# GpSimd's splits of two weight matrices put into other stretches of a fused attention and MLP kernel

### Which function is being tuned?

```
q_bits, k_bits = (q @ proj > 0), (k @ proj > 0)        # 6 bits, a bucket number each
attn = softmax(where(q_bucket == k_bucket, q @ k.T / 8, -1e9))
x = attn @ v                                            # heads side by side: [2, 768, 512]

x_prev = x shifted by one position
xk, xr = mu_k * x + (1 - mu_k) * x_prev, mu_r * x + (1 - mu_r) * x_prev
x = sigmoid(xr @ w_r) * (relu(xk @ w_k) ** 2 @ w_v)     # w_v: 1024 x 512, "the second dense weights"

h = relu(x @ w_in); u, v = h[..., :512], h[..., 512:]   # w_in: 512 x 1024, "the gating weights"
out = (u * (w_spatial @ normalise(v) + b_spatial)) @ w_out
```

### Which lines change?

Six slices of w_v are split after GpSimd has scaled the output of head 13 (step h = 15 of its loop), the other two after that of head 14 (h = 16). The split of w_in waits until the first group of tokens has ended all of its 16 products. No operation is added or taken away.

```diff
+VALUE_SLICES = 6
...
+            def value_weights(c):
+
+                split(wv_hi[:, c, :], wv_lo[:, c, :], wv_raw[:, c, :], wv_split, 2 * c)
...
             for h in range(n_heads + 2):
...
                 if 0 <= h - FIRST_WEIGHTS < WEIGHT_PARTS:
                     weight_columns(h - FIRST_WEIGHTS)
-            pool.wait_ge(wv_loaded, 16)
-            pool.wait_ge(pv_done, TILES)
-            for c in range(FT):
-                split(wv_hi[:, c, :], wv_lo[:, c, :], wv_raw[:, c, :], wv_split, 2 * c)
+                if h == n_heads - 1:
+                    pool.wait_ge(wv_loaded, 16)
+                    pool.wait_ge(st_ready, T * h + 1)
+                    for c in range(VALUE_SLICES):
+                        value_weights(c)
+                if h == n_heads:
+                    pool.wait_ge(pv_done, T * (n_heads - 1))
+                    for c in range(VALUE_SLICES, FT):
+                        value_weights(c)
+
             pool.wait_ge(wi_loaded, 16)
+            pool.wait_ge(group_ready, MIX_GROUPS)
             for c in range(KT):
                 split(wi_hi[:, c, :], wi_lo[:, c, :], wi_raw[:, c, :], wi_split, 2 * c)
```

More of the change, by code:

```diff
@@ L419, in weight_columns, with split @@
                 pool.wait_ge(wa_split, w + 1)
+            def split(hi, lo, raw, done, count):
+                pool.tensor_scalar(hi, raw, 1.0, 1.0, ALU.mult, ALU.mult).then_inc(done, 1)
+                pool.wait_ge(done, count + 1)
+                pool.tensor_tensor(lo, raw, hi.bitcast(F32), ALU.subtract).then_inc(done, 1)
+                pool.wait_ge(done, count + 2)
+            def value_weights(c):
+                split(wv_hi[:, c, :], wv_lo[:, c, :], wv_raw[:, c, :], wv_split, 2 * c)
             pool.wait_ge(set_up, SET_UP)
```

### What did one profiled run look like?

How to read it: one execution, slowest core, us unless ns; L and a number is a source line. 1 busy time by engine, 2 the same in 40 slices (tenths; PEclk the granted TensorE clock), 3 DMA queues, 4 the chain that set the end, 5 groups by cost and what they waited for, 6 DMA issues and landing times.

```text
span 587.2 us, 9231 instructions
## 1 busy us (share of the span) xinstructions
PE 554.3 (94%) x3200; PEld 518.8 (88%) x3200; DVE 367.8 (63%) x624; ACT 334.0 (57%) x682; POOL 244.5 (42%) x223
## 2 busy tenths in 40 slices
PE   2899999999999999979998999999999999999997
PEld 1699989898999899859998999999988999889996
DVE  3588888888888888988987364354013464034440
ACT  2799989899999899776527454444102411224112
POOL 3735396766676672336990000000499280000000
PEclk9999999999999999999999999999999999999999
DMA  7979966666666754114000000000420000200002
GB/s 193 304 184 291 155 132 151 144 149 149 149 149 148 150 122 109 28 28 146 26 2 0 0 0 0 0 0 1 170 91 2 0 2 19 89 1 0 1 15 94
DMA packets 34216, 49.79 MB, mean 85 GB/s; under 512 B 16000, under 2 KB 18432, under 8 KB 34176
## 3 DMA queue, kind: packets, MB, share of 16 engines
q1 hardware_dynamic: 33504, 48.37, 33.0%
q10 hardware_dynamic: 672, 0.92, 0.6%
HBM read 24.06 MB, written 3.19 MB: 46 GB/s over the span
## 4 chain that ended last, share of the span: by engine, by line
PE 65%; DVE 11%; DMA 8%; ACT 6%; issue 6%; SPq 2%; POOL 0%; ACTq 0%; DVEq 0%; POOLq 0%
PE st L590 22%; PE turn L590 14%; DMA recip_rows<-recips 6%; PE st L536 6%; PE turn L547 6%; PE o_ps L562 6%; PE o_ps L590 5%; PE m_ps L590 5%; DVE turned_lo L870 2%; PE m_ps L515 2%; DVE xm_lo L905 2%; ACT prob L704 2%; DVE row_min L864 2%; ACT turned_hi L711 2%; DVE shifted L900 2%
## 5 line engine op out<-in xcount | busy, mean ns | idle before, releaser
L864 DVE TENSOR_REDUCE row_min<-st 128x1 f32<-128x768 f32 x96 | 91.4, 952 | 26.8 <-PE st L536 26.7
L870 DVE TENSOR_TENSOR turned_lo<-turn,turned_hi 128x384 fp32r<-128x384 f32 x192 | 97.5, 549 | 8.4 <-ACT turned_hi L711 8.1
L711 ACT ACTIVATE turned_hi<-turn 128x384 fp32r<-128x384 f32 x192 | 84.1, 489 | 17.2 <-PE turn L547 15.1
L704 ACT ACTIVATE prob<-st,row_min 128x768 f32<-128x768 f32 x96 | 86.8, 904 | 11.8 <-DVE row_min L864 10.7
L547 PE MATMUL turn<-ident,prob 128*128 128x128 f32 x576 | 81.8, 277 | 2.0 <-DVE turned_lo L870 1.9
L562 PE MATMUL o_ps<-turned_hi,v_pair 128*128 128x384 f32 x192 | 73.6, 383 | 8.0 <-DVE o_sb L879 7.3
L547 PEld LDWEIGHTS turn<-ident,prob 128*128 128x128 f32 x576 | 65.2, 140 | 14.0 <-issue 8.0
L562 PE MATMUL o_ps<-turned_lo,v_pair 128*128 128x384 f32 x192 | 64.5, 336 | 0.0
L443 POOL TENSOR_SCALAR x_hi<-x_t 128x384 fp32r<-128x384 f32 x16 | 9.2, 577 | 121.5 <-PE st L590 109.4
L536 PE MATMUL st<-xk,xq 128*128 128x384 f32 x192 | 50.6, 344 | 3.6 <-DMA yk<-part_lo 2.6
L407 POOL TENSOR_TENSOR x_t<-o_sb,recip_b 64x768 f32<-64x768 f32 x16 | 29.8, 1861 | 51.1 <-DMA recip_b<-recip_rows 50.9
(11 more groups left out here) (216 smaller groups left out, 1386.4 us busy)
## 6 DMA issues: line engine op xcount, KB each, us to landing
raw<-in_q_t SPq DMA_DIRECT2D x16, 192.0 KB, 4.6
raw<-in_k_t SPq DMA_DIRECT2D x16, 192.0 KB, 4.8
xk<-part_hi SPq DMA_DIRECT2D x16, 192.0 KB
xq<-part_hi SPq DMA_DIRECT2D x16, 192.0 KB
yq<-part_lo SPq DMA_DIRECT2D x16, 192.0 KB
v_raw<-in_v SPq DMA_DIRECT2D x16, 192.0 KB, 4.9
o_moved<-o_sb SPq DMA_DIRECT2D x16, 192.0 KB
recip_b<-recip_rows SPq DMA_DIRECT2D x16, 192.0 KB, 4.9
```

Of the source, the lines that this page charges most:

```text
L704: act.activation(prob[:, g % T, :].rearrange("p (c k) -> p c k", c=2), st[g % 2][:, :, 0:HALF], ACT.Exp, scale=-1.0, bias=row_min[:, t:t + ...
L711: act.activation(turned_hi[:, u % 3, n * HALF:(n + 1) * HALF], turn[n][:, 0:HALF], ACT.Copy).then_inc(hi_done, 1)
L864: dve.tensor_reduce(row_min[:, g % T:g % T + 1], st[g % 2][:, :, 0:HALF], AX_XY, ALU.min).then_inc(min_done, 1)
L870: dve.tensor_tensor(turned_lo[:, u % 3, cols], turn[n][:, 0:HALF], turned_hi[:, u % 3, cols].bitcast(F32), ALU.subtract).then_inc(lo_done, 1)
```

### How long did it take before?

| | |
|---|---|
| time, median of 3 runs | 592.0 us (591.54 to 594.76) |
| the profiled execution: its time, its span | 588.98 us, 587.2 us |
| TensorE matmul (PE) busy | 554.3 us, 94% |
| VectorE (DVE) busy | 367.8 us, 63% |
| ScalarE (ACT) busy | 334.0 us, 57% |
| GpSimd (POOL) busy | 244.5 us, 42% |
| the chain that ended last | PE 65%, DVE 11%, DMA 8%, ACT 6%, issue 6% |

### What happened to the run time?

Run time went down by 0.5%.

The changed kernel takes 588.4 us (median of 20 runs, 586.8 to 594.62), the kernel before 591.99 us (20 runs, 588.78 to 595.51): a ratio of 0.995, 95% interval 0.9927 to 0.9974, so some 3.0 us (1.5 to 4.3) less. The ratio is estimated from the single runs; it is not the quotient of the two medians, which differ by 3.6 us. Timed a second time it was 588.31 us (12 runs) against 590.79 us (17 runs), a ratio of 0.9972 (0.9948 to 0.9996), some 1.7 us. It is a small gain that both comparisons show. The profiled execution took 587.58 us, span 585.8 us (before 588.98 and 587.2 us).

A forecast was written before the change was run, and what follows sets the result against it. The prediction took TensorE to set the pace where the change acts. A gain of 4.3 us in group 0 less 3 us at the attention's end gave about -1.3 us of 592.0: 590.7 us, range 587.3 to 594.2.

The forecast's parts named there:

- Group 0 took 4.8 us more than its products need, and 4.3 of them come back.: First mixing group: 46.4 us against 41.6 needed, as GpSimd's splits slow VectorE and TensorE waits; clearing them gains 4.3 us.
- The w_in split slows the squares of group 1 but costs nothing.: Second mixing group: squares slow again but are needed only when the w_v products begin, 25 us in; cost nothing.
- Minima and turned remainders read PSUM and run on undisturbed.: End of the attention: VectorE's score minima and turned remainders read PSUM and should not be slowed by the splits.
- The tail costs 3 us.: End of the attention: splits run into the first mixing steps, costing 3 us on the path to the first mixing products.
- five to eight mixing instructions each lose 0.4 to 0.9 us: End of the attention: this many SBUF-reading mixing instructions are slowed beside GpSimd's work; basis of the 3 us estimate.
- A slice takes some 2.4 us, and the scaling of head 14 slides some 2 us later.: End of the attention: six slices from about 244 to 259 us push head 14's scaling later; two more slices follow.
- Slower if the minima are slowed as well: Strongest way to a slower time: minima and turned remainders slowed, fourteen us of attention stretch by half a dozen; 596 us.
- faster by over 0.5%: Whole kernel: outcome case of a time lower by more than 0.5%, given a chance of 0.22.
- within 0.5%: Whole kernel: outcome case of a time changed by no more than 0.5%, given a chance of 0.67.
- the 1.3 that the prediction added up: Net gain over the kernel: -4.3 us in group 0 plus 3 us at the attention's end, about -1.3 us.

### Why was the prediction right in its shape, and where it was not?

The main cause of the outcome: while GpSimd runs an instruction that reads SBUF, VectorE's instructions with two inputs in SBUF are held. The change takes 35 us of such work out of the first group's channel mixing, where VectorE had fallen so far behind that TensorE waited, and puts part of it at the end of the attention, beside VectorE's first mixing steps and ahead of GpSimd's scaling of head 14, where TensorE waits as well. The first two groups go from 88.05 us (mean of four traces, 87.9 to 88.3) to 83.92 (two traces), 4.1 us gained. The tail of the attention, from VectorE's copy of head 15's first half out of `o_ps` to the first mixing product, goes from 19.5 us (18.2 to 20.6) to 22.5, 3.1 us lost. What is left by the traces is 1.1 us; by the timed runs it was 3.0 us (1.5 to 4.3) and, in a second comparison, 1.7 us (0.2 to 3.1).

Point by point:

- "Group 0 took 4.8 us more than its products need, and 4.3 of them come back." The size was right, the place was not. Groups 0 and 1 need 2 x 41.6 = 83.2 us, took 88.0 and now take 83.9. But the prediction got the length of group 0, 46.4 us, by assuming that group 1 ran without stalls. Group 0 took 43.0 us and group 1 44.8: TensorE waited 0.64 us for a remainder of the squares in group 0, and in group 1 1.50 us for a mixing remainder and 1.17 us for VectorE's output of group 0. So group 0 gained 0.9 us and group 1 3.2. The reason given, VectorE's slowed squares and mixing, holds: the square went from 1.46 to 0.56 us, and VectorE is busy 8.2 us less in all.
- What the prediction did not see is that either half of the move would have done it. With w_v alone split early the two groups took 85.0 us, with w_in alone split late 84.2. VectorE can absorb one of the two blocks (19.6 us of splitting w_v, 15.9 us of w_in) in the slack of group 0, and only both in a row bring it past the point where TensorE needs its output. So, by these single traces, the early split of w_v bought just 0.3 us in the groups over the late split of w_in, with a tail 1.0 us longer; and the kernel with w_in alone split late took 588.5 us, as long as the changed one.
- "The w_in split slows the squares of group 1 but costs nothing." Right: a remainder takes 2.75 us at 321.52, and group 1 takes no more than the 41.6 us of its products.
- "Minima and turned remainders read PSUM and run on undisturbed." Right: 0.96 us and 1.01 us for two, with GpSimd splitting beside them.
- "The tail costs 3 us." The size was right (3.1 us), the way to it only in part. The step that failed: "five to eight mixing instructions each lose 0.4 to 0.9 us". Half of the loss was one instruction. Before, GpSimd's scaling of head 14 caught VectorE's `xm_lo` alone ahead of the copy (2.16 us, 0.55 when free); now its two instructions caught `shifted` and `xm_lo` one after the other (2.12 and 2.15 us). That is 1.5 us more on `shifted` (0.58 before) and, with 0.5 us more on the small `sums_eps` ahead of it (0.69 for 0.16), TensorE waited 4.87 us (2.79 before). The last 1.1 us lie between the end of that wait and the first mixing product: 4.9 us in place of 3.9. Two causes stand there side by side. The seventh and eighth slice held two mixing instructions (1.21 us for 0.79, 0.96 for 0.54), and VectorE, without a pause, came to the next turned remainder 0.9 us later behind the wait than before. And the granted clock had fallen to 0.50; in a trace of the kernel before where it fell, with no slice there, the same stretch took 0.9 us longer than in one where it did not. By these numbers each alone could make some 0.9 of the 1.1 us (an estimate), and no run separates them. Together 3.1 us, between the first traces of the two kernels. That this is the 3 us of the prediction is in part luck.
- "A slice takes some 2.4 us, and the scaling of head 14 slides some 2 us later." A slice beside the attention takes 2.08 us; the sixth ended at 256.03 and the scaling began at 256.10 us. Against the first trace of the kernel before that is no slide: 12.8 us behind the copy of head 15's first half in place of 12.5. Against its other three traces it is one: there the scaling's two instructions begin 9.4 and 13.0 to 13.4 us behind that copy, in the changed kernel 12.8 and 14.7.
- "Slower if the minima are slowed as well", 596 us: did not happen.
- Predicted 590.7 us in 587.3 to 594.2, measured 588.4 us; the ratio of 0.995 lies on the border between "faster by over 0.5%" and "within 0.5%". The traces of the changed stretch give 1.1 us, close to the 1.3 that the prediction added up, and the timed gain is larger. Two things may hold the rest, and neither is shown to. One is the clock: of 59 executions of the kernel before that were timed beside the experiments only 6 have a mean granted clock of 1.00, but three of the four traced ones have. The fourth, whose clock fell in the tail, took 108.6 us from the copy of head 15's first half to the third group, 2.1 us more than the changed kernel (106.5 in both traces). The other is the stretch ahead of that copy, where both kernels have the same instructions: the kernel before reached the copy at 243.8 to 246.8 us and the changed one at 242.6 and 243.3. Chance is enough for this, as four traces of one kernel spread over 3.0 us there, and three kernels with the changed one's instructions up to there (w_in late alone; four slices early; the scaling held back too) reached it at 245.0 to 247.4. It stays open whether that is part of the timed gain.

That TensorE's long wait in the tail comes from the collision was shown from both sides, by one trace each. With four slices early and four behind the attention, so that no split runs beside the mixing steps, the wait is 2.79 us, the tail 20.0 us and the kernel takes 586.5 us (ratio 0.9928 to the kernel before, 0.99 to 0.9955). With head 14's scaling held back as well, `xm_lo` takes 0.55 us, the wait is 1.19 us and the tail 17.7 us; but the scalings then held the later mixing steps, TensorE waited 3.9 us for those and then ran at half clock, and the time was 591.4 us, no gain at all.

SBUF — State Buffer, in the Trainium skill, section "Who interferes with whom", states the rule behind this: VectorE's second read port is GpSimd's only one, an instruction of VectorE with two SBUF inputs and one of GpSimd that reads SBUF exclude each other for the whole instruction, and one of VectorE with at most one SBUF input goes free, outside its 2-port modes. The trace agrees: `shifted` (two SBUF inputs) ended 0.4 us after the scaling instruction that ran when it started, and the turned remainder (one input in PSUM) stayed at 1.01 us for two.

TensorE: Matmul & The Clock Gate, in the Trainium skill, section "Why this matters for your kernels", warns that a gap between bursts of matmuls brings the clock back to half. Here the fall to 0.50 came behind both waits of 4.9 us and the one of 3.9 us, and behind a wait of 2.79 us in three traces and not in two others.

### What carries over to other kernels?

Moving GpSimd's elementwise work does not make it free; ask what VectorE does beside its new place. Here it cost nothing beside VectorE instructions that read PSUM (0.96 and 1.01 us with and without it) and stopped those with two inputs in SBUF (2.12 us for 0.58), so a stretch of attention with PSUM operands was a good place and the hand-over between two phases, where both engines' outputs are awaited, a bad one. Before moving two blocks, try each alone: when an engine has slack for one of them, moving the second buys little (0.3 us here, with a tail 1.0 us longer). A start worked back from a later mark holds only if nothing stalled in between: look for the waits themselves. And after holding work back, look for the next thing that waits behind it.

### What did the runs show of the hardware that was not expected?

- A wait of TensorE of 2.79 us was followed by a fall of the granted clock (0.56 in the next 3 us) in one trace of the kernel before and by none in two others with the same wait; the 1.19 us waits for the same copy, in two traces, were not followed by one. The fall cost 0.9 us up to the first mixing product (4.62 us for 3.75 from the end of the wait). Behind a wait of 3.9 us the half clock lasted 6.8 us.
- A slice's two instructions take 0.62 and 1.29 us on GpSimd beside the attention but 0.81 and 1.47 beside the squares of group 0 (2.08 and 2.45 us from slice to slice): GpSimd too was 18% slower there, beside VectorE's instructions with two inputs in SBUF.
- VectorE's tiny `sums_eps` (6 elements a partition, one input) took 0.16 us when free and 1.61 us in the kernel before at 242.03 us, ending just after GpSimd's scaling that ran from 241.80 to 243.61: an instruction with a single SBUF input was held as well.
